# Transposes of the next round's rows inside the last tile of a round, routing that waits for the logits only, and constant products moved

**Profile.** One profiled execution on the slowest core, in us unless ns is written; L12 is line 12 of the kernel. 1 busy time (PEld: TensorE's weight loads), 2 busy tenths in 40 slices (PEclk: granted clock), 3 DMA queues, 4 the chain that ended last, 5 costly groups with the idle time before them and its releaser, 6 DMA issues.

```text
span 1151.6 us, 23346 instructions
## 1 busy us (share of the span) xinstructions
PE 1072.5 (93%) x8616; PEld 905.8 (79%) x8617; DVE 800.7 (70%) x1697; ACT 604.3 (52%) x1187; POOL 511.3 (44%) x621
## 2 busy tenths in 40 slices
PE   6889999999999999999999999797899999999996
PEld 4778999888889888888999888695676776777774
DVE  6999999999999999999999999106222222222221
ACT  3677777778778777878787776410111111111110
POOL 1436666666656666556666565422311111111111
PEclk9889999999999999999999999896899999999998
DMA  6830000111110110000000000290142715511110
GB/s 143 256 73 22 9 1 9 42 36 28 30 29 8 34 44 22 15 2 15 2 15 2 15 8 8 95 358 15 56 176 68 276 38 182 181 36 36 35 36 4
DMA packets 81685, 70.85 MB, mean 62 GB/s; under 512 B 61935, under 2 KB 61935, under 8 KB 81586
## 3 DMA queue, kind: packets, MB, share of 16 engines
q1 hardware_dynamic: 77586, 58.26, 16.2%
q0 software_dynamic: 4000, 11.28, 3.0%
HBM read 60.08 MB, written 11.27 MB: 62 GB/s over the span
## 4 chain that ended last, share of the span: by engine, by line
DVE 43%; PE 38%; issue 7%; SPq 4%; ACT 3%; POOL 2%; DMA 1%; ACTq 0%; POOLq 0%; DVEq 0%
DVE BIG L890 20%; DVE BIG L881 20%; PE SIX L1262 14%; PE PM L1269 11%; PE PM L1138 4%; PE SIX L1269 2%; PE PM L1135 2%; SPq L462 1%; PE PM L1170 1%; SPq L461 1%; SPq L450 1%; PE SIX L1097 1%; DVE NB L867 1%; PE SIX L1247 1%; PE SIX L1082 1%
## 5 line engine op out<-in xcount | busy, mean ns | idle before, releaser
L881 DVE MAX8 BIG<-BIG 128x8 f32<-128x576 f32 x576 | 404.5, 744 | 11.3 <-ACT BIG L695 11.3
L890 DVE MATCH_REPLACE8 BIG<-BIG 128x576 f32<-128x576 f32 x432 | 316.7, 739 | 0.0
L1138 PE MATMUL PM<-XM,WMIX 128*128 128x128 f32 (+3 forms) x1824 | 231.4, 281 | 12.6 <-ACT KSQ L754 7.3
L1138 PEld LDWEIGHTS PM<-XM,WMIX 128*128 128x128 f32 x1824 | 217.8, 192 | 21.0 <-ACT KSQ L754 9.3
L1016 DVE TENSOR_SCALAR WMIX<-SIX 128x512 f32<-128x512 f32 x22 | 15.2, 692 | 238.8 <-PE SIX L1262 238.8
L543 POOL TENSOR_TENSOR P<-BIG,P 128x576 f32<-128x576 f32 x96 | 133.8, 1415 | 71.1 <-ACT P L683 70.9
L1135 PE MATMUL PM<-KSQ,WMIX 128*128 128x128 f32 (+3 forms) x1216 | 149.9, 279 | 3.3 <-ACT SG L758 1.8
L1135 PEld LDWEIGHTS PM<-KSQ,WMIX 128*128 128x128 f32 x1216 | 143.2, 192 | 7.3 <-issue 3.4
L1269 PE MATMUL PM<-BIG,WMIX 128*128 x288 | 126.6, 592 | 0.0
L656 POOL DMA_INDIRECT out<-WMIX,RT x25 | 25.0, 1001 | 204.9 <-ACT WMIX L836 190.6
L1097 PE MATMUL SIX<-BIG 128*64 128x128 f32 (+1 forms) x1600 | 97.2, 271 | 7.5 <-ACT BIG L701 7.5
(11 more groups left out here) (139 smaller groups left out, 1405.1 us busy)
## 6 DMA issues: line engine op xcount, KB each, us to landing
BIG<-in_moe_w SPq DMA_DIRECT2D x16, 2048.0 KB, 13.5
x_rows<-XROW SPq DMA_DIRECT2D x24, 192.0 KB, 2.2
BIG<-in_k SPq DMA_DIRECT2D x32, 128.0 KB, 2.4
BIG<-in_q SPq DMA_DIRECT2D x32, 128.0 KB, 2.5
BIG<-in_v SPq DMA_DIRECT2D x32, 128.0 KB, 2.4
WMIX<-in_moe_w_k SPq DMA_DIRECT2D x1, 2048.0 KB, 9.2
WMIX<-in_moe_w_v SPq DMA_DIRECT2D x1, 2048.0 KB, 14.6
WMIX<-in_moe_w_r SPq DMA_DIRECT2D x1, 1024.0 KB, 11.1
```

Source lines behind the costliest of these rows:

```text
L881: nc.vector.max(TOP[:, n % 2, t, 8 * r:8 * r + 8], src[:, t, :]).then_inc(top, 1)
L890: nc.vector.match_replace(WK[:, t, :], TOP[:, n % 2, t, 8 * r:8 * r + 8], src[:, t, :], NEG).then_inc(top, 1)
L1138: last = nc.tensor.matmul(o, (wk if kind == "k" else wr)[:, c, f * 128:(f + 1) * 128], XM[:, at % 2, "kr".index(kind), c, 0:n], start=(c = ...
```

**Old kernel.**

| what | value |
|---|---|
| median of 3 runs | 1157.72 us (1154.68 to 1158.64) |
| the profiled execution's own time | 1153.38 us |
| its span in the profile | 1151.6 us |
| TensorE (PE) busy | 1072.5 us (93%) |
| VectorE (DVE) busy | 800.7 us (70%) |
| ScalarE (ACT) busy | 604.3 us (52%) |
| GpSimd (POOL) busy | 511.3 us (44%) |
| k and r products of the last block, 96 on the chain | 743.98 us, 17.37 us |
| first operation of the lists on VectorE | 777.81 us |
| first transposes of an expert tile | 811.47 us |
| hidden products of the first expert tile | 812.85 us, 10.23 us |
| end of the last output products | about 1140.6 us |

**Computes.**

```python
# attention: q, k, v are (4, 8, 576, 64)
scores = scale * np.matmul(q, k.transpose(0, 1, 3, 2))
kth = np.partition(scores, -32, axis=-1)[..., -32:-31]
scores = np.where(scores >= kth, scores, -1000000000.0)
out = softmax(scores) @ v                  # heads joined: x is (4, 576, 512)
# channel mix: d_ff = 1024
xk = mu_k * x + (1.0 - mu_k) * x_prev      # xr likewise, x_prev is x one token earlier
k = np.maximum(xk @ w_k, 0.0)
x = 1.0 / (1.0 + np.exp(-(xr @ w_r))) * (k * k @ w_v)
# experts: w1 is (8, 512, 1024), w2 is (8, 1024, 512)
logits = np.einsum('bsd,de->bse', x, w_gate)
local_gate = sigmoid(x @ w_local)
for b in range(B):
    prev_e = -1
    for s in range(S):
        fresh_e = int(np.argmax(logits[b, s]))
        e = fresh_e if s == 0 or local_gate[b, s] < 0.5 else prev_e
        prev_e = e
        p = softmax(logits[b, s])
        out[b, s] = p[e] * (np.maximum(x[b, s] @ w1[e], 0.0) @ w2[e])
```

**Patch.** In the expert tiles, the last tile of a round transposes the first rows of the next round too, between its own hidden and output products, and ScalarE copies them before it evicts Y; the transposes at the start of a round are left out, but for the first. The hardware loop has three passes instead of four, and the fifth round is written out after it, still with its conditions. VectorE starts the lists after the last logits job instead of after all jobs, and TensorE waits for all jobs before its products for the experts. Four products of constants come at the step that ends the attention, one before its product with V and three after it; one of the fill products in the lists is taken out.

```diff
--- before.py
+++ after.py
@@ -259,6 +259,7 @@
 EXPERTS_AT = [NSTEPS + 2 + 2 * e for e in range(WSLOTS)]
 assert EXPERTS_AT[-1] < NSLOTS
 UNROLL = 5
+ROUNDS = ETILES // UNROLL
 PAD = NT
 
 WARM_UP = 2
@@ -820,14 +821,12 @@
                 wait(act, h_done, 2 * t)
                 nc.scalar.activation(XGT[:, :, :], PTR2.rearrange("p (c x) -> p c x", c=DC), ACT.Copy).then_inc(xgt_ready, 1)
 
-            def expert_tile(t, i, u):
-                if u == 0:
-                    xgt(t)
+            def expert_tile(t, i, u, follows=True):
                 def compute():
 
                     wait(act, h_done, 2 * t + 1)
                     nc.scalar.activation(HT[:, 0:FC // 2, :], PS[:, 0, :].rearrange("p (f x) -> p f x", x=TILE), ACT.Relu).then_inc(ht_act, 1)
-                    if u < UNROLL - 1:
+                    if follows:
                         xgt(t + 1)
 
                     wait(act, tile_done, t + 2)
@@ -835,7 +834,7 @@
                     wait(act, rt_done, t + 1)
                     nc.scalar.activation(Y[:, u, :], PY[u % 3][:, :], ACT.Copy, scale=RT[:, u, 1:2].bitcast(f32)).then_inc(y_done, 1)
 
-                if isinstance(t, int):
+                if isinstance(t, int) and t < UNROLL:
                     compute()
                     return
                 with act.If(used > t):
@@ -845,16 +844,19 @@
                     wait(act, y_done, t + 2)
                     wait(act, xgt_ready, t + 1)
                     act.sem_inc(ht_act, 1)
-                    if u < UNROLL - 1:
+                    if follows:
                         act.sem_inc(xgt_ready, 1)
                     act.sem_inc(y_done, 1)
 
+            xgt(0)
             for u in range(UNROLL):
                 expert_tile(u, 0, u)
             used = act.value_load(USED, min_val=NT // TILE, max_val=ETILES)
-            with act.Fori(1, ETILES // UNROLL) as i:
+            with act.Fori(1, ROUNDS - 1) as i:
                 for u in range(UNROLL):
                     expert_tile(i * UNROLL + u, i, u)
+            for u in range(UNROLL):
+                expert_tile((ROUNDS - 1) * UNROLL + u, ROUNDS - 1, u, follows=u < UNROLL - 1)
 
         @block.vector
         def _(dve):
@@ -923,7 +925,7 @@
 
             NTK = B * CH
             dve.wait_ge(late_consts_in, 16)
-            dve.wait_ge(job_out, NJOBS)
+            dve.wait_ge(job_out, max(j for j, (kind, _, _) in enumerate(JOBS) if kind == "l") + 1)
             L = LG[:, :, :, :].rearrange("p b c e -> p (b c) e")
             iota = over(const("iota8", RC), NTK, 1)
             link(nc.vector.tensor_reduce(MX[:, :], L[:, :, 0:E], AX.X, ALU.max))
@@ -1182,11 +1184,16 @@
                     scores(k + 1)
                 if 0 <= k - LAG < NSTEPS:
                     turn(k - LAG)
+                if k - LAG == NSTEPS - 1:
+                    pe.wait_ge(s_ready, NSTEPS)
+                    keep_clock(1)
                 job_parts(k, "A")
                 if k < NSTEPS:
                     idle(k, "A")
                 if 0 <= k - LAG < NSTEPS:
                     with_v(k - LAG)
+                if k - LAG == NSTEPS - 1:
+                    keep_clock(3)
                 job_parts(k, "B")
                 if k + 1 < NSTEPS:
                     idle(k, "B")
@@ -1208,6 +1215,7 @@
                     last = nc.tensor.transpose(SEQ[n][:, c // (CH // 2), c % (CH // 2), :], FK[:, n, c:NTK:CH], ident[0:RC, 0:RC])
             last.then_inc(route_pe, 1)
             fill(2)
+            pe.wait_ge(job_out, NJOBS)
             pe.wait_ge(route, ROUTE["experts"])
             for h in range(2):
                 last = mm(PS[0:32, h, 0:HS], const("bsel", B), ES[:, h * HS:(h + 1) * HS])
@@ -1228,7 +1236,7 @@
             mm(PM[1][0:1, 32:32 + E], NP[:, 3:4], ident[0:32, 0:E])
             mm(PM[1][0:1, 32 + E:33 + E], const("once", 32), NP[:, 2:3]).then_inc(route_pe, 1)
 
-            fill(3)
+            fill(2)
             for n in range(LANE_PARTS):
                 pe.wait_ge(route, ROUTE[f"lanes{n}"])
                 pe.wait_ge(fields_done, 3 if n < LANE_PARTS // 2 else 6)
@@ -1270,15 +1278,12 @@
                                                 start=(f == 0), stop=(f == FC - 1))
                     return last
 
-                if u == 0:
-                    x_transposes(t, i, u)
-
                 def compute():
                     wait(pe, xgt_ready, t + 1)
                     hidden(0)
                     hidden(1)
-                    if u < UNROLL - 1:
-                        x_transposes(t + 1, i, u + 1)
+                    if follows:
+                        x_transposes(t + 1, i + (u + 1) // UNROLL, (u + 1) % UNROLL)
                     wait(pe, ht_act, t + 1)
                     wait(pe, y_done, t + 1)
                     output([0, 1, 2, 3])
@@ -1295,17 +1300,20 @@
                 with pe.Else():
 
                     wait(pe, y_done, t + 2)
-                    if u < UNROLL - 1:
+                    if follows:
                         pe.sem_inc(xt_done, 1)
                     pe.sem_inc(h_done, 2)
                     pe.sem_inc(tile_done, 1)
 
+            x_transposes(0, 0, 0)
             for u in range(UNROLL):
                 expert_tile(u, 0, u)
             used = pe.value_load(USED, min_val=NT // TILE, max_val=ETILES)
-            with pe.Fori(1, ETILES // UNROLL) as i:
+            with pe.Fori(1, ROUNDS - 1) as i:
                 for u in range(UNROLL):
                     expert_tile(i * UNROLL + u, i, u)
+            for u in range(UNROLL):
+                expert_tile((ROUNDS - 1) * UNROLL + u, ROUNDS - 1, u, follows=u < UNROLL - 1)
 
 
 def shape_constants():
```

**Predicted.** From the first expert tile on, the kernel was taken as bound by TensorE. Round boundaries 6.5, earlier routing 2.0 and products of constants 1.0 sum to 9.5 us gained: 1148.2 us, range 1143.5 to 1153.

**Effect.** The kernel now needs 0.86% less time.

In runs side by side the changed kernel took 1144.92 us (median of 6, 1143.88 to 1150.03) against 1156.63 us of the kernel before (median of 6, 1153.95 to 1158.64): ratio 0.9914, 95% interval 0.9895 to 0.9933, so 7.7 to 12.1 us faster. The prediction was 1148.2 us with a range from 1143.5 to 1153.

The account below looks back on a forecast made before the run.

Parts of the forecast that it names:

- the four places where one round of five expert tiles ends: Expert tiles: transposes and their copy placed between hidden and output products gain 1.7 us per boundary, about 6.5 us together.
- The reading that gave the term: Round boundaries in the expert tiles: 1.88 us gap plus 0.24 slower products less 0.44 of transposes, 1.7 us gained each.
- the step that the next round's rows would be there in time: Expert tiles: the row gathered for the next round has had four tiles' time to arrive, so no new wait.
- One reason given for the gap: Round boundary, 1.88 us: transposes come only after the outputs, and ScalarE evicts Y before it copies them.
- The earlier start of the lists, 2.0 us: Routing on VectorE needs only the logits, not the last block's row transposes and their eviction: about 2.0 us go.
- what follows, up to the first gather, is a serial chain that shifts along: Routing after its earlier start: everything up to the first gather moves along with it, keeping the gain of about 2.0 us.
- The fill product taken out: Lists: one product fewer saves nothing on the path, may disturb the first expert tile's clock; its hidden products take 10.23 us.
- The products of constants ahead of the last block, 1.0 us: TensorE's idle 3 us before the last block: they fit and keep the clock, about 1 us gained, nothing if they overrun.

**Why the prediction was right, and where it was not.**

**The sum and the main cause.** The prediction put 6.5 us of its 9.5 us on the four places where one round of five expert tiles ends, and that is the main cause of the measured outcome. With the change in the expert tiles alone the kernel took 1148.0 us against 1155.95 us, ratio 0.9943 (0.9915 to 0.9971), about 6.6 us (3.4 to 9.8) of the 9.9 us that the ratio of the whole change gives. The profile of the whole change has the stretch from the second tile's hidden products to the last outputs at 303.46 us instead of 310.22, 6.76 us less, and with this part alone it is 303.46 us too. The reading that gave the term, 1.88 us between two products at a boundary, 0.24 us by which the products behind it are slower, less the 0.44 us that the transposes need, was right to a few tenths for the four together. So was the step that the next round's rows would be there in time: all 21 changes of tile now take 7.30 or 7.31 us, so no new wait came.

**One reason given for the gap was wrong.** The prediction named two: that the transposes come only after the outputs, and that ScalarE evicts Y before it copies them. With TensorE's transposes moved and ScalarE's copy left behind Y, the kernel took 1156.8 us against 1155.5 (ratio 1.0007, 0.999 to 1.0023), and a boundary took 8.65 to 9.20 us instead of 8.22 to 8.76 with the fifth round written out likewise and the transposes at their old place. So the place of the transposes cost nothing by itself: at the first boundary of the kernel before they end at about 888.2 us, while Y's eviction runs to 888.5 and the copy starts at 888.8. The gap was ScalarE's chain of Y, the branch of the loop and the copy. The early transposes are needed all the same, since without them ScalarE has nothing to copy before Y. The change works because it moves both. With the fifth round merely written out, 1.2 us of the boundaries went in the profile (1154.7 us against 1155.95, ratio 0.9985, 0.997 to 1.000): this part of the gap went with the form of the loop. At the last three boundaries there the copy starts 0.59 us after the start of Y's eviction instead of 0.77 to 1.00, and it is mostly the loop's register and branch steps between the two that got shorter; which of them wasn't isolated.

**The earlier start of the lists, 2.0 us.** The size was right where it was read: from the last logits product to the first operation of the lists it was 2.50 us and is 0.31, 2.19 less. The step that failed is "what follows, up to the first gather, is a serial chain that shifts along". The chain got longer, from 28.57 to 30.58 us, in the profiled execution, as its last twelve lane products, which build the table of tiles, took 5.34 us at a granted clock of 0.50 instead of 3.35 at 1.00 and 0.78. With the waits moved alone the kernel took 1152.9 us against 1155.95, ratio 0.998 (0.9963 to 0.9997), so some gain is there in the median, of a size that the runs leave between 0.3 and 4.3 us.

**The fill product taken out.** The prediction feared for the first expert tile's hidden products (10.23 us). They took 9.36. The lane products ahead of them slowed instead, and it was tempting to blame the missing product. With it put back the lane products took 3.38 us, but the lists still 30.26 and the kernel 1145.1 us, as without it (1144.9): six other small products and a fill product ran at half the clock earlier in the lists and held VectorE up. Nor is the early start of the lists needed for the loss: five kernels have the same instructions in the lists and the late start, and their lists took 28.6 us (before), 28.3 (only the expert tiles' change), 29.6 (only the fifth round written out), 30.15 (only the four products at the end of the attention) and 31.8 (the transposes moved without the copy). With the waits moved alone they took 30.2. All three kernels with the early start lie at 30.2 to 30.6 us, so that it has a part in the loss isn't excluded either. The Trainium skill, "TensorE: Matmul & The Clock Gate", section "What's actually happening", says that the window by which activity is judged is free-running and doesn't begin anew with a kernel, so that the change of clock falls elsewhere from run to run. The traces, which are of different kernels, agree in so far as the low clock lies at other products of nearly the same lists: at 784 to 788 us with the third fill product put back, at 798 to 804 in the changed kernel. An unchanged kernel too gets another clock from one execution to the next: in 20 executions the kernel before took from 1151.2 us, at a mean granted clock of 0.972, to 1158.6 us, at 0.958. Whether its lists take part in this wasn't measured, since each kernel had one profile; that the loss is chance of an execution is argued from this and not shown.

**The products of constants ahead of the last block, 1.0 us.** The mechanism was right and the term somewhat small: the last block's k and r products took 15.84 us instead of 17.37, 1.53 less, with the clock at 1.00 from the first. With these four products alone the same 15.84 us came out and the kernel took 1150.9 us against 1155.5, ratio 0.9969 (0.9956 to 0.9983). Its median gain of 3.6 us is more than the stretch explains; what else they brought stays open. In the profile of the changed kernel another 0.35 us went with the logits' products (1.51 us against 1.86), but they took 2.13 us with the four products alone, so that isn't their doing.

**How it summed up.** 6.76 + 2.19 + 1.53 make 10.5 us; the lists gave 2.01 of it back, and 1.0 came from smaller differences of the clock and of the attention's length. The prediction's 9.5 met the span's 9.5 because the term that it missed was made good by these, and that is luck. The predicted time, 1148.2 us, was 3.3 us too high: 1.1 of them come from its starting point, 1157.72 us, as the kernel before took 1156.63 in the runs side by side, and the median gain there was 11.7 us and not 9.5. Timed alone, the three parts give 6.6, 2.3 and 3.6 us by their ratios, 12.5 together, against 9.9 for the whole change. The intervals are too wide to say whether the parts overlap.

**What to carry to other kernels.**

Where a hardware loop's end shows a gap on the busiest engine, follow the chain through the gap before moving anything: the work to be moved is what ends the wait (here ScalarE's copy behind Y), and the work that feeds it only has to be early enough. A pipeline that is carried over within an unrolled body should be carried over the loop's end too; writing out the last round, still with its conditions, cost code and no time here (ratio 0.9985 when it was done alone). A saving ahead of a chain of small operations with TensorE in it should be checked at the chain's other end, since the granted clock can shift: here 2.19 us were saved ahead of the chain and 2.01 lost in it.

**What the hardware showed that was not expected.**

Three products of constants of 2.84 us together, put into an idle gap of 3.17 us just ahead of the last block's dense products, took nothing from the path and gave 1.5 us back: the clock was 1.00 from 742 to 750 us, where before it was 0.92 from 742 to 744 and 0.50 from 744 to 746. The same kind of product inside the lists, at clock 0.50, took 5.42 us for three and stood in the way: with the waits moved alone and with the four products alone, all 24 lane products came right behind them, at 799.00 us in the first.
